# Zeroing half of the keys, loading V per pair, and reordering the first expert tile

## What was changed

VectorE zeroes, in eight memsets ahead of its loop over steps, only the half of each K tile that belongs to the other head. The loads of K wait for no memset; TensorE's first scores of each pair wait for that pair's two. V is laid out and loaded per pair of heads, the first of these loads by ScalarE's queue. The opening burst has 14 products in place of 17, the one behind the routing products 20 in place of 12, and two more follow the first tile's transposes. The first tile multiplies all by x_high first, as soon as x_high is there, and then by x_low.

```diff
-        vwin = rest("vwin", [128, 2, NQ, HEADS, OUTC], F32)
+        vwin = rest("vwin", [128, 2, PAIRS, NQ, 2, OUTC], F32)
...
-                if b == 0:
-                    sp.wait_ge(zeros_ready, PAIRS)
                 for hh in range(2):
                     rows = slice(hh * HD, (hh + 1) * HD)
                     sp.dma_start(kT[rows, n, hh, :], k_t[b, n][rows]).then_inc(qk_loaded[b % 2][n], 16)
 
-            def load_v(b):
+            def load_v(b, n):
                 if b >= 2:
-                    sp.wait_ge(pv_done, STEPS * (b - 1))
-                sp.dma_start(vwin[:, b % 2].rearrange("p t h c -> p (t h c)"), v_win[b]).then_inc(v_loaded[b % 2], 16)
+                    sp.wait_ge(pv_done, STEPS * (b - 2) + PAIR_STEPS * (n + 1))
+                sp.dma_start(vwin[:, b % 2, n].rearrange("p t h c -> p (t h c)"), v_win[b, n]
+                             ).then_inc(v_loaded[b % 2][n], 16)
...
             load_pair(0, 0, q_too=False)
             load_pair(0, 1)
-            load_v(0)
             sp.dma_start(wg[:, :, :], w_gates.rearrange("p (k e) -> p k e", k=KD)).then_inc(small_loaded, 16)
             sp.dma_start(convw[:, :, :], conv_t.rearrange("p (k t) -> p k t", k=KD)).then_inc(small_loaded, 16)
+            load_v(0, 1)
             load_pair(0, 2)
+            load_v(0, 2)
             load_pair(0, 3)
+            load_v(0, 3)
             load_pair(1, 0)
+            load_v(1, 0)
             load_pair(1, 1)
-            load_v(1)
+            for n in range(1, PAIRS):
+                load_v(1, n)
...
-                    load_v(b + 2)
+                    for n in range(PAIRS):
+                        load_v(b + 2, n)
...
+            def zero_other_head(n):
+
+                for hh in range(2):
+                    d.memset(kT[(1 - hh) * HD:(2 - hh) * HD, n, hh, :], 0.0).then_inc(zeros_ready, 1)
+
             for n in range(PAIRS):
-                d.memset(kT[:, n], 0.0).then_inc(zeros_ready, 1)
+                zero_other_head(n)
...
             act.dma_start(qT[:, 0, 0, :], q_t[0, 0]).then_inc(qk_loaded[0][0], 16)
+            act.dma_start(vwin[:, 0, 0].rearrange("p t h c -> p (t h c)"), v_win[0, 0]).then_inc(v_loaded[0][0], 16)
...
                     pe.wait_ge(qk_loaded[b % 2][n], 48 * (b // 2 + 1))
+                    if b == 0:
+                        pe.wait_ge(zeros_ready, 2 * (n + 1))
...
-                if n == 0 and i == 0:
-                    pe.wait_ge(v_loaded[b % 2], 16 * (b // 2 + 1))
+                if i == 0:
+                    pe.wait_ge(v_loaded[b % 2][n], 16 * (b // 2 + 1))
...
-            keep_clock(warm, 17, 7)
+            keep_clock(warm, 14, 7)
...
-            keep_clock(w_high[:, 0, :], 12, 5)
+            keep_clock(w_high[:, 0, :], 20, 5)
...
+            def up_high_first():
+
+                e = expert_of(0)
+                pe.wait_ge(xin_high, 1)
+                for c in range(CHUNKS // 2):
+                    pe.wait_ge(split_done, CHUNKS * e + c + 1)
+                    for kk in range(c * KD // 2, (c + 1) * KD // 2):
+                        for half in range(2):
+                            for part, w in enumerate(weights(e, kk * FF + half * 512, 512)):
+                                mm(bank[:, 1 + half, :], x_high[:, kk * 128:(kk + 1) * 128], w,
+                                   start=kk == 0 and part == 0, stop=False)
+                pe.wait_ge(xin_split, 1)
+                for kk in range(KD):
+                    for half in range(2):
+                        ins = mm(bank[:, 1 + half, :], x_low[:, kk * 128:(kk + 1) * 128],
+                                 weights(e, kk * FF + half * 512, 512)[0], start=False, stop=kk == KD - 1)
                 ins.then_inc(ups_done, 1)
...
             transpose_x(0, 0)
-            up(0)
+            keep_clock(w_high[:, 0, :], 2, 5)
+            up_high_first()
```

More of the change, by code:

```diff
@@ L258, in build @@
         qk_loaded = [[sem(f"qk_loaded{i}_{n}") for n in range(PAIRS)] for i in range(2)]
-        v_loaded = [sem(f"v_loaded{i}") for i in range(2)]
+        v_loaded = [[sem(f"v_loaded{i}_{n}") for n in range(PAIRS)] for i in range(2)]
         scores_done = sem("scores_done")
@@ L1240, in times_v @@
                 for u in range(UNITS):
-                    h = PAIR_HEAD[n] + u % 2
                     ins = mm(bank[0:QB, 4 + j % 2, u * OUTC:(u + 1) * OUTC], probsT[:, j % 2, u * QB:(u + 1) * QB],
-                             vwin[:, b % 2, PW * i + u // 2, h, :], start=True, stop=True)
+                             vwin[:, b % 2, n, PW * i + u // 2, u % 2, :], start=True, stop=True)
                 ins.then_inc(pv_done, 1)
@@ L1360, in up @@
                 ins.then_inc(ups_done, 1)
+            def up_high_first():
[13 more added lines that the diff above has]
+                                 weights(e, kk * FF + half * 512, 512)[0], start=False, stop=kk == KD - 1)
+                ins.then_inc(ups_done, 1)
             def transpose_hidden(s):
@@ L1492, in windows @@
         tiles = np.stack([rows[:, :, QB * t:QB * t + KB] for t in range(NQ)], axis=1)
-        return tiles.transpose(0, 3, 1, 2, 4).reshape(BATCH, KB, NQ * HEADS * OUTC)
+        pairs = np.stack([tiles[:, :, h:h + 2] for h in PAIR_HEAD], axis=1)
+        return pairs.transpose(0, 1, 4, 2, 3, 5).reshape(BATCH, PAIRS, KB, NQ * 2 * OUTC)
     def by_partition(a):
```

## The computation

```
# attention: B, H, S, D = 4, 8, 576, 64
scores = q @ k^T / 8
mask: heads 0-3: 0 <= rel < 32;  heads 4-7: 0 <= rel < 128 and rel % 4 == 0
x = softmax(scores) @ v                       # heads side by side: (4, 576, 512)

# experts: 8, of 512 -> 1024 -> 512
logits = x @ w_gate
e = argmax(logits) where the token starts a run (local gate < 0.5), else the e before it
out = softmax(logits)[e] * (relu(x @ w1[e]) @ w2[e])

# gated projection
gate = sigmoid(causal conv of 5 taps over out)
result = (gate * (out @ w_val)) @ w_out
```

## Where the time went without the edit

| what | value |
|---|---|
| median of 3 runs | 578.41 us (578.33 to 578.6) |
| profiled execution | 576.25 us |
| its span in the trace | 574.5 us |
| PE busy | 540.1 us (94%) |
| DVE, ACT, POOL busy | 261.8, 216.2, 258.3 us |
| DMA moved | 128.42 MB, mean 224 GB/s |

### Its profile

One profiled execution on the slowest core, in us unless ns is written; L12 is line 12 of the kernel. 1 busy time (PEld: TensorE's weight loads), 2 busy tenths in 40 slices (PEclk: granted clock), 3 DMA queues, 4 the chain that ended last, 5 costly groups with the idle time before them and its releaser, 6 DMA issues.

```text
span 574.5 us, 10038 instructions
## 1 busy us (share of the span) xinstructions
PE 540.1 (94%) x3261; PEld 457.8 (80%) x3261; DVE 261.8 (46%) x851; ACT 216.2 (38%) x505; POOL 258.3 (45%) x167
## 2 busy tenths in 40 slices
PE   7899999996799999999999999999998686999997
PEld 3799988984578888888888888888786676999986
DVE  4677766777521321212311212311123599989700
ACT  2777776771021211211211211211223365564322
POOL 3000206061578579470572958695664425521210
PEclk8999999996899999999999999999999699999999
DMA  5878999748598979976579679999843511311012
GB/s 164 240 248 257 328 248 332 200 131 283 158 330 304 378 278 366 329 282 228 188 250 384 221 279 328 336 339 350 286 156 104 153 39 44 104 48 46 37 73 92
DMA packets 60948, 128.42 MB, mean 224 GB/s; under 512 B 9632, under 2 KB 16032, under 8 KB 60384
## 3 DMA queue, kind: packets, MB, share of 16 engines
q1 hardware_dynamic: 36736, 68.43, 36.2%
q0 software_dynamic: 17392, 46.93, 25.0%
q10 hardware_dynamic: 6768, 12.36, 6.2%
HBM read 104.28 MB, written 23.41 MB: 222 GB/s over the span
## 4 chain that ended last, share of the span: by engine, by line
PE 66%; DMA 15%; POOL 6%; DVE 5%; issue 4%; ACT 2%; SPq 1%; POOLq 0%; ACTq 0%; DVEq 0%; PEldq 0%
PE bank L1204 43%; DMA stage<-in_moe_w 8%; PE bank L1221 7%; PE bank L1242 5%; POOL w_low L607 4%; DMA w_high<-in_moe_w 3%; PE bank L1230 2%; PE bank L1365 2%; DMA x_tokens<-x_plain 2%; PE bank L1265 2%; DVE gate_acc L1012 2%; DMA vwin<-in_v 1%; PE bank L1254 1%; PE bank L1428 1%; PE bank L1336 1%
## 5 line engine op out<-in xcount | busy, mean ns | idle before, releaser
L607 POOL TENSOR_TENSOR w_low<-stage,w_high 128x2048 fp32r<-128x2048 f32 x32 | 147.0, 4610 | 93.0 <-DMA stage<-in_moe_w 48.0
L1055 ACT ACTIVATE probs<-shifted,negmax 96x128 f32<-96x128 f32 x192 | 66.4, 395 | 37.5 <-PE bank L1230 20.3
L1204 PE MATMUL bank<-w_high,x_high 128*128 x184 | 74.4, 404 | 2.6 <-DVE x_low L956 1.7
L1204 PE MATMUL bank<-w_high,h_high 128*128 x184 | 73.8, 401 | 0.1
L1204 PE MATMUL bank<-w_low,x_high 128*128 x184 | 72.4, 394 | 0.0
L1204 PE MATMUL bank<-w_high,x_low 128*128 x184 | 72.4, 394 | 0.0
L956 DVE TENSOR_TENSOR x_low<-bank,x_high 128x512 fp32r<-128x512 f32 x25 | 17.3, 690 | 120.9 <-ACT x_high L1100 120.9
L1204 PE MATMUL bank<-w_high,h_low 128*128 x184 | 72.0, 391 | 0.0
L1204 PE MATMUL bank<-w_low,h_high 128*128 x184 | 71.8, 390 | 0.0
L1100 ACT CAST x_high<-bank 128x512 fp32r<-128x512 f32 x25 | 14.7, 588 | 140.2 <-PE bank L1336 140.2
L1117 ACT CAST h_high<-bank 128x512 fp32r<-128x512 f32 x50 | 26.9, 590 | 103.6 <-PE bank L1365 97.9
(11 more groups left out here) (186 smaller groups left out, 1040.0 us busy)
## 6 DMA issues: line engine op xcount, KB each, us to landing
w_high<-in_moe_w POOLq DMA_DIRECT2D x32, 1024.0 KB, 11.7
stage<-in_moe_w SPq DMA_DIRECT2D x32, 1024.0 KB, 8.4
y_sorted<-y_sb ACTq DMA_DIRECT2D x25, 256.0 KB, 5.7
vwin<-in_v SPq DMA_DIRECT2D x4, 1560.0 KB, 8.0
x_sorted<-gathered SPq DMA_DIRECT2D x21, 256.0 KB, 6.9
x_in<-x_sorted ACTq DMA_DIRECT2D x21, 256.0 KB, 5.5
kT<-in_k SPq DMA_DIRECT2D x32, 152.0 KB, 4.7
out<-o_sb SPq DMA_DIRECT2D x18, 256.0 KB, 2.0
```

Source lines behind the costliest of these rows:

```text
L607: g.tensor_tensor(low, stage[:, c % 2, :], high.bitcast(F32), ALU.subtract).then_inc(split_done, 1)
L1055: a.activation(probs[:, j % 2, u, :], shifted[:, j % 2, u, :], ACT.Exp, bias=negmax[:, j % 2, u:u + 1], scale=-1.0).then_inc(exp_done, 1)
L1204: ins = mm(dst, l, r, start=first and i == 0, stop=last and i == 2)
```

## A guess before measuring

It took TensorE's waits in two places as the bound: opening 5.0 us plus first expert tile 2.7, less perhaps 0.5, together 7.2 to 7.7. Keeping about 7.2 of 578.4 gave 571.2 us, range 569.5 to 574.5.

## On the chip

Change in run time: -1.5%.

| what | before | after |
|---|---|---|
| median | 578.56 us (20 runs, 575.32 to 585.23) | 571.02 us (20 runs, 566.54 to 576.56) |
| ratio | | 0.9845, 95% interval 0.9822 to 0.9868 |
| profiled execution | 576.25 us, span 574.5 us | 566.54 us, span 564.8 us |

The medians are 7.5 us apart; the ratio says 7.6 to 10.3 us. The medians are over all 20 runs, the ratio over those in the fast state alone.

What follows compares the result with a forecast made beforehand.

Steps and rivals of the forecast that it cites:

- The first expert tile: First expert tile on TensorE: starting with x_high and filling the waits saves 0.9 and 1.85 us, sum 2.7 us.
- the saving stays: Behind the two places: transfers are released by work that moves along, so what is saved there counts at the end.
- K behind the zeroing: Opening: K's loads stand behind four memsets of 1.07 us; issued at once, the first scores begin 3.0 us sooner.
- The burst as what then holds the scores: Opening: with K early, the burst holds the scores; 14 of its 17 parts end near 6.9 us, an estimate.
- The wait for V: Opening, first product with V: the first pair's V comes early, which takes the wait of 1.28 us away.
- The first scores running faster: Opening: the eight first score products (3.63 us) run faster right behind the burst, an estimated 0.7 us.
- overshoot: First expert tile: filler products running past the wait they fill would cost perhaps 0.5 us of the 2.7.
- The way to slower: Four smaller V loads per batch share the queue with x_plain's store; its 11.39 us wait met again gives 582.6 us; slower 0.04.

Runs made afterwards that it cites:

- The opening's part alone: The changed kernel with 12 filler products, none behind the transposes, and the first tile's passes in the old order: 573.33 us, ratio 0.9894 to before.
- the first tile's alone: The kernel before with only 20 filler products, two behind the transposes, and x_high multiplied first at the first expert tile: 578.0 us, ratio 0.9942.

## Review

### Why the prediction was right, with two terms mis-sized

The main cause of the 7.5 us between the medians (578.56 and 571.02 us) is the opening: the loads of K no longer wait for four memsets, and V's first part comes early. The seventh step's scores start at 19.05 us in place of 24.74, 5.69 us sooner, and later work moves with it. The first expert tile gives another 1.98 us. From there the saving stays, as forecast: from the second tile's second group of products to the end it takes 405.4 us before and 405.8 after. The sum, 7.67 us, is what the medians show; 7.2 us was forecast. The ratio's 9.0 us (7.6 to 10.3) is more, and where the rest lies is not shown. One place is the old opening, which is not the same each time: in a second execution of it the seventh step came at 26.91 us and not 24.74, while three executions of the new one had it at 19.04 to 19.10.

- **K behind the zeroing (said: 3.0 us).** The first scores start at 7.04 us instead of 9.92, 2.88 us sooner. The main cost was read rightly. With the zeroing and the shorter burst alone, V still in one load per batch, the seventh step was 4.23 us sooner; with V per pair alone, K still behind the memsets, 1.33 us. So K, with what follows from it at the scores, is three quarters of the opening. The eight half memsets are no shorter in sum than the four whole ones were (0.56 us against 1.07 each, twice as many); what pays is that no transfer waits for them. The Trainium skill, "VectorE: DVE Perf Modes", section "Zero memsets can be issued as uint32 (trn2)", says a memset takes one cycle per element. Here the time does go with the elements of a row, 1216 and 608, at 0.88 and 0.92 ns each, and not with the partitions, 128 and 64; how long a cycle is, no run here shows.
- **The burst as what then holds the scores (said: it ends near 6.9 us).** The scores started right behind the 14 products, at 7.04 us, with no idle time. The estimate was lucky in part: 14 of 17 equal parts of the old burst would have ended at 6.58 us, and a burst's length is not fixed, 5.34 to 6.46 us for 17 products and 5.92 to 6.10 for 14 in four executions each. With 17 in the otherwise changed kernel the scores moved by 0.30 us, in one run whose 17 took 5.72 us against 5.94 for the 14; what the three products left out are worth stays open.
- **The wait for V (said: 1.28 us).** It is gone. With the zeroing alone, V's single load kept TensorE waiting 1.07 us, and that kernel's seventh step was 1.46 us later than the whole change's.
- **The first scores running faster (said: 0.7 us).** This term was too small, and makes the miss in the opening (5.69 against 5.0): the eight products took 1.89 us where they had taken 3.63, and the transposes behind them start 1.98 us after the first of them in place of 3.42, which is 1.44 us. With K's 2.88 and V's 1.28 that makes 5.60 of the 5.69 us. Before, TensorE idled 2.2 us between burst and scores, and the granted clock over 7 to 12 us was 0.80, part of it at the lower of the two levels, 1.2 GHz; after, there is no gap and it stays at 1.00, 2.4 GHz. The Trainium skill, "TensorE: Matmul & The Clock Gate", section "What's actually happening", says that a monitor sets the clock by how busy the engine has been recently; the two stretches agree. In the other kernels too: where the gap stayed (2.48 us, with V per pair alone) the eight took 3.52 us, where it went with the zeroing and burst alone 1.89.
- **The first expert tile (said: 2.7 us).** The mechanism held, the term was too large: 1.98 us. The first product comes 1.65 us after the first transpose in place of 2.38, 0.73 and not 0.9, since 0.31 us pass between the end of the cast to x_high and the first product. The 24 products fell from 7.34 to 5.74 us, 1.60 and not 1.85. And 0.35 us come back before the second tile's second group: the gap to the second tile's products grew from 3.13 to 3.33 us, and its first 24 products from 5.61 to 5.75. The fillers did not overshoot: the transposes still waited 0.18 us for their rows. Without the fillers the granted clock was 0.79 again over the tile's stretch and the 24 products took 7.33 us; 1.27 us of the 1.98 are the clock, 0.71 the order of the passes.
- **The way to slower (said: V's loads delay the store of x_plain).** That store does hold the kernel, but how long differs between executions of one code. VectorE's wait for it in the third batch was 2.65 us before and 0.92 us in the changed kernel's profile; with the first tile as before it was 4.02 us, and without the fillers 3.65 us, both the same program as the changed kernel up to that point. So the further 2 us by which the two profiled spans differ (9.7 against 7.67) can't be booked to the change: 1.7 of them are this wait, and 0.9 a wait for logits read back (1.48 us on VectorE) that the trace of before has and that of after has not, less some tenths lost later. Whether V per pair makes the store's wait longer on average stays open: it was 1.94 to 4.02 us in four of the five executions with V per pair, and 0.57 to 2.65 in the three without. The median gain of 7.5 us beside a sum of 7.67 leaves little room for it.
- **The parts add up.** The opening's part alone has a ratio of 0.9894 (6.1 us), the first tile's alone 0.9942 (3.4 us), together 9.5 us; the whole 0.9845, 9.0 us. Each ratio is known to 1 to 3 us only, so the sizes above rest on the traces, mostly one execution each.

### What to carry to other kernels

A transfer that waits for a fill of its own tile can often be freed by filling only the part that it does not write, and letting the reader wait for both; the fill itself need not get shorter. When runs of one kernel spread over 10 us and the change is worth 7, compare stages by fixed markers in the traces instead of spans: a wait for a landing transfer that differs between executions would have been booked as a gain. Price an idle gap on TensorE with the slower work behind it, not by its own length alone.

### What had not been expected of the hardware

A short wait can cost more than its length. Where the wait for the store of x_plain held TensorE for 1.26 us (before), the granted clock stayed at 1.00 from 90 to 100 us. With the opening's changes and the old first tile it was held for 2.63 us, the clock read 0.50 from 90 to 95 us, and the scores of the next two steps came 3.82 and 4.16 us apart in place of 2.36. From the seventh step to the first tile's transposes this took 128.74 us against 125.44. The two waits on TensorE, and the stretch behind the shorter one, from the timelines and the table by stretch:

```profile
92.82 0.38 PE L1254 MATMUL bank<-ident,x_plain 96*128 96x96 f32 x2 [1.26 <-DVE lg_dil L801]
```

```profile
87.62 0.38 PE L1265 MATMUL bank<-ident,x_plain 96*128 96x96 f32 x2 [2.63 <-DVE lg_dil L805]
```

```profile
95.00:100.00 5.00, 5.00 (x50) 4.54 (x49) 3.46 (x25) 3.64 (x13) 1.24 (x1) 1.00 0.98 352
```

With the burst of 17 in the changed kernel two waits of 2.09 and 2.61 us made it 137.89 us. Only the first is for the store. Behind the second stands a sum of logits on VectorE that took 4.46 us in place of 0.21, while GpSimd worked on a piece of w_low; the same pieces ran in the other executions without that, and the cause stays open.
